# Moving weight loads and projection tiles around the end of an attention stage

**Profiler page.** How to read it: one execution, slowest core, us unless ns; L and a number is a source line. 1 busy time by engine, 2 the same in 40 slices (tenths; PEclk the granted TensorE clock), 3 DMA queues, 4 the chain that set the end, 5 groups by cost and what they waited for, 6 DMA issues and landing times.

```text
span 369.2 us, 5746 instructions
## 1 busy us (share of the span) xinstructions
PE 342.8 (93%) x2196; PEld 314.7 (85%) x2196; DVE 184.7 (50%) x273; ACT 173.7 (47%) x500; POOL 129.7 (35%) x140
## 2 busy tenths in 40 slices
PE   7678999999974696899999999999999999999997
PEld 7466798798864695899999999999999998888886
DVE  3575454453445434498544443269999995000000
ACT  2999667677652564220000222378888883011101
POOL 2597335435254465676433787500000000000000
PEclk9899999999997599899999999999999999999999
DMA  7568252351001210102000032201111001111011
GB/s 261 205 219 254 100 186 108 107 166 33 2 0 51 78 29 28 28 31 58 30 0 2 28 83 61 57 30 28 51 37 28 2 0 45 43 58 57 30 57 57
DMA packets 12279, 25.18 MB, mean 68 GB/s; under 512 B 1622, under 2 KB 1878, under 8 KB 12252
## 3 DMA queue, kind: packets, MB, share of 16 engines
q1 hardware_dynamic: 12240, 24.79, 20.3%
q10 hardware_dynamic: 12, 0.03, 0.0%
HBM read 21.67 MB, written 3.15 MB: 67 GB/s over the span
## 4 chain that ended last, share of the span: by engine, by line
PE 78%; POOL 8%; issue 4%; ACT 4%; DVE 3%; DMA 2%; SPq 0%; POOLq 0%; ACTq 0%
PE psum L410 71%; DMA raw<-weights 2%; PE psum L492 2%; PE psum L466 2%; POOL vn_r L968 2%; DVE vw L633 2%; PE psum L480 2%; POOL a_sb L961 1%; ACT vn_r L805 1%; POOL wv_r L358 1%; POOL rstd L974 1%; PE psum L461 1%; ACT a_sb L757 1%; POOL wu_r L358 1%; ACT u_x L800 0%
## 5 line engine op out<-in xcount | busy, mean ns | idle before, releaser
L410 PE MATMUL psum<-y_r,i_hi 128*128 128x384 f32 x256 | 64.9, 334 | 0.0
L410 PE MATMUL psum<-sg_r,vn_r 128*128 128x384 f32 x288 | 51.7, 341 | 5.0 <-POOL sg_r L358 5.0
L410 PEld LDWEIGHTS psum<-sg_r,vn_r 128*128 128x128 f32 x288 | 51.4, 193 | 5.4 <-POOL sg_r L358 5.4
L410 PE MATMUL psum<-x_r,wu_r 128*128 128x384 f32 x192 | 40.6, 368 | 9.8 <-ACT u_x L787 9.8
L961 POOL TENSOR_TENSOR a_sb<-a_sb,rinv 96x512 f32<-96x512 f32 x32 | 32.6, 1037 | 48.2 <-DVE rinv L596 48.2
L410 PEld LDWEIGHTS psum<-x_r,wu_r 128*128 128x128 f32 x192 | 37.0, 209 | 11.0 <-ACT u_x L787 10.4
L410 PEld LDWEIGHTS psum<-y_r,i_hi 128*128 128x128 f32 x256 | 46.1, 188 | 0.0
L757 ACT ACTIVATE a_sb<-psum,bias 96x128 f32<-96x128 f32 x128 | 44.8, 363 | 0.5
L410 PE MATMUL psum<-y_r,i_lo 128*128 128x384 f32 x128 | 42.8, 334 | 0.0
L883 ACT ACTIVATE y_r<-yw 128x384 fp32r<-128x384 f32 x16 | 8.4, 526 | 67.9 <-DVE yw L698 67.9
L410 PE MATMUL psum<-wv_r,x_r 128*128 128x512 f32 x144 | 35.5, 398 | 1.4 <-POOL wu_r L358 1.4
(11 more groups left out here) (86 smaller groups left out, 581.5 us busy)
## 6 DMA issues: line engine op xcount, KB each, us to landing
raw<-weights SPq DMA_DIRECT2D x37, 256.0 KB, 2.7
qk_sb<-qk SPq DMA_DIRECT2D x16, 448.0 KB, 4.7
v_sb<-v_win SPq DMA_DIRECT2D x16, 256.0 KB, 4.3
result<-ob SPq DMA_DIRECT2D x11, 256.0 KB, 2.0
b_bc<-b_sg SPq DMA_DIRECT2D x1, 384.0 KB, 4.0
result<-ob SPq DMA_DIRECT2D x2, 128.0 KB, 1.7
mask_in<-masks ACTq DMA_DIRECT2D x2, 13.1 KB
g_sb<-g_ln SPq DMA_DIRECT2D x1, 2.0 KB, 2.7
```

Source lines behind the costliest of these rows:

```text
L410: last = nc.tensor.matmul(psum[0:m, bank, 0:n], stat(a, t), mov(b, t), start=(t == 0 and i == 0), stop=(t == tiles - 1 and i == 2))
```

**Starting point.**

- median of 3 runs: 371.62 us (370.39 to 374.22)
- profiled execution: 371.19 us, span 369.2 us
- mean granted TensorE clock: 0.972
- PE busy: 342.8 us (93% of the span), 2196 matmuls
- weight loads on PE: 314.7 us (85%)
- DVE, ACT, POOL busy: 184.7, 173.7, 129.7 us
- moved by DMA: 25.18 MB

**Computes.**

```python
for c in range(nc):                         # 24 chunks of 32 queries, windows of up to 56 keys
    k_full = concat([mem_k, k[l_start:r_end]]); v_full = concat([mem_v, v[l_start:r_end]])
    a = softmax(q_c @ k_full.T / sqrt(64))  # with 8 memory keys in front
    out[c] = a @ v_full
x = out                                     # batch, token, 8 heads * 64 = 512
h = gelu(x @ w_in); u, v = h[..., :512], h[..., 512:]
v_n = (v - mean(v)) / sqrt(var(v) + 1e-6) * g_ln
v_s = einsum('ts,bsd->btd', w_sg, v_n) + b_sg
x = x + (u * v_s) @ w_out
h = relu(x @ w_in2); conv_out = depthwise_conv3(h, conv_w)
out = (h * sigmoid(conv_out)) @ w_out2
```

**Change tried.** It keeps every computation and moves work:

- the attention's scratch leaves the space of w_sg: `qk_sb`, `v_sb`, one `a_sb`, the masks and the small tiles lie in the upper half of `vn_r`, two `a_sb` under `vw`; the mask input goes to w_sg's space. The rings of q/k and of v have 3 places, not 4; `vw` has 4, not 3;
- all nine chunks of w_sg are split within the attention: chunks 1 and 2 on POOL before rows 0 are normalised, chunk 3 before rows 1, and chunk j from 4 on in step j;
- steps 9 and 13 have one projection tile, not two, the tiles behind move up by one or two places, and tiles 18, 19 and 20 stand between the last attend and the last half;
- one mask load goes to SP's queue, ahead of all others, and the masks are converted in two pieces;
- in DVE's order x part 0 comes behind maximum 4, and x parts 2 and 3 before maximum 5; ACT copies x 2 before exponentials 5, and x 3 still after them;
- in the tail the chain of vw tiles is pipelined: DVE takes statistics i before it normalises i-1, POOL takes deviation i+1 before low part i, and ACT's order is written anew.

```diff
-QK_RING, V_RING, A_RING, M_RING = 4, 4, 3, 4
+QK_RING, V_RING, A_RING, M_RING = 3, 3, 3, 4
 WARM_UP, WARM_N = 6, 160
 
 F_FROM = 6
-F_SLOTS = {6: (0, 1), 7: (None, 2), 8: (3, 4), 9: (5, 6), 10: (7, 8), 11: (None, 9), 12: (10, 11),
-           13: (12, 13), 14: (14, 15), 15: (16, 17), 16: (None, 18), 17: (None, 19)}
-F_AFTER = 20
+F_SLOTS = {6: (0, 1), 7: (None, 2), 8: (3, 4), 9: (None, 5), 10: (6, 7), 11: (None, 8), 12: (9, 10),
+           13: (None, 11), 14: (12, 13), 15: (14, 15), 16: (None, 16), 17: (None, 17)}
+F_AFTER = 18
...
-    return ring + [("f", F_AFTER)]
+    return ring + [("f", f) for f in range(F_AFTER, F_LAST)]
...
-EARLY_SG = 5
-C_LATE = C_SG + EARLY_SG
-SPLIT_ATTN = {1: 1, 2: 2, 3: 3, 4: 4, 5: 5, 6: 6, 7: 7, 9: 8, 10: 9, 11: 10, 12: 11, 13: 12}
 POOL_HI = (1, 2, 3)
+SPLIT_BEFORE = {1: 0, 2: 0, 3: 1}
+SPLIT_AFTER = {4: 4, 5: 5, 6: 6, 7: 7, 8: 8, 9: 9, 10: 10, 11: 11, 12: 12, 13: 13, 14: 14, 15: 15, 16: 16}
...
+    first = [("qk", 0), ("chunk", 0), ("qk", 1), ("chunk", 1), ("qk", 2), ("chunk", 2), ("v", 0),
+             ("qk", 3), ("chunk", 3), ("v", 1), ("qk", 4), ("v", 2), ("chunk", 4), ("qk", 5), ("v", 3)]
+    attended_at = {n: i for i in range(ATTN_STEPS) for n in attends(i)}
...
+        events.append((p - QK_RING + 0.2, ("qk", p)))
+        events.append((attended_at[p - V_RING] + 0.9 if p >= V_RING else 0, ("v", p)))
+    for j in range(5, C_O):
+        events.append((SPLIT_AFTER[j - 2] + 1.1 if j - 2 in SPLIT_AFTER else 3.0, ("chunk", j)))
+    return first + [e[1] for e in sorted(events) if e[1] not in first]
...
+        R_VL = R_B + 24 * KB
+        qk_sb = at("qk_sb", R_VL, [P, QK_RING, UQ + UK], F32)
+        v_sb = at("v_sb", R_VL + 10 * KB + 512, [P, V_RING, 2, UB, D], F32)
+        a_sb = [at(f"a_sb{i}", (R_VL + 16 * KB + 512, R_U, R_U + 4 * KB)[i], [P, 2, UB, KEYS], F32)
+                for i in range(A_RING)]
+        mask_b = at("mask_b", R_VL + 20 * KB + 512, [P, MQ + MK], BF16)
+        mask_in = at("mask_in", R_3, [P, MQ + MK], F32)
...
-        vw = at("vw", R_U, [P, 3, HALF_FF], F32)
-        tmp = at("tmp", R_U + 6 * KB, [P, 2, TB], F32)
+        vw = at("vw", R_U, [P, 4, HALF_FF], F32)
+        tmp = at("tmp", R_CONV, [P, 2, TB], F32)
...
-            if C_LATE <= j < C_O:
-                eng.wait_ge(transposed, 2 * NPR)
...
+            sp.dma_start(mask_in[D:D + N_C, :], masks).then_inc(masks_in[1], 16)
...
-                if n == 0:
-                    pe.wait_ge(mask_ok, 2)
+                if n % KT == 0 and n // KT < 2:
+                    pe.wait_ge(mask_ok, 2 * (n // KT + 1))
...
             for i in range(NPR):
-                if i == 4 or i == 5:
-                    x_parts(i - 4)
-                elif i > F_FROM:
+                if i == 5:
+                    x_parts(1)
+                    copy_transposed(3)
+                    invert_sum(4)
+                    x_parts(2)
+                    x_parts(3)
+                    take_max(5)
+                    continue
+                if i > F_FROM:
                     x_parts(i - 3)
                 take_max(i)
                 if i >= 1:
                     invert_sum(i - 1)
+                if i == 4:
+                    x_parts(0)
                 if i >= 2:
                     copy_transposed(i - 2)
-                if i == 5:
-                    x_parts(2)
-                    x_parts(3)
             invert_sum(NPR - 1)
-            statistics(0)
             x_parts(13)
             copy_transposed(14)
+            statistics(0)
+            x_parts(14)
+            copy_transposed(15)
             normalise(0)
             statistics(1)
-            normalise(1)
-            statistics(2)
-            x_parts(14)
-            copy_transposed(15)
-            normalise(2)
-            statistics(3)
-            normalise(3)
-            statistics(4)
             x_parts(15)
-            normalise(4)
-            for i in range(5, B * ST):
+            for i in range(2, B * ST):
                 statistics(i)
-                normalise(i)
+                normalise(i - 1)
+            normalise(B * ST - 1)
...
+                if i >= 4:
+                    act.wait_ge(vn_lo, i - 3)
+                elif i == 0:
+                    act.wait_ge(transposed, 2 * (NPR - 2))
+                elif i == 2:
+                    act.wait_ge(transposed, 2 * (NPR - 1))
+                nc.scalar.activation(vw[:, i % 4, :], v_h[:, i, :], ACT.Gelu_apprx_tanh).then_inc(v_ok, 1)
...
                 elif i == F_FROM:
-                    copy_x(2)
                     copy_x(3)
                 elif i > F_FROM:
                     copy_x(i - 3)
-                if i in SPLIT_ATTN and SPLIT_ATTN[i] not in POOL_HI:
-                    split_hi(act, SPLIT_ATTN[i])
+                if i == 5:
+                    copy_x(2)
+                for j in SPLIT_AFTER:
+                    if SPLIT_AFTER[j] == i:
+                        split_hi(act, j)
                 set_bias(i)
...
+            evict(15)
             gelu_v(0)
-            evict(17)
             copy_x(13)
             gelu_v(1)
+            split_hi(act, 16)
+            evict(16)
+            gelu_v(2)
+            copy_x(14)
             vn_hi_part(0)
-            gelu_v(2)
+            gelu_v(3)
+            evict(17)
             vn_hi_part(1)
+            copy_x(15)
+            gelu_v(4)
             evict(18)
-            copy_x(14)
-            gelu_v(3)
             vn_hi_part(2)
-            split_hi(act, C_LATE)
-            gelu_v(4)
+            gelu_v(5)
             evict(19)
             vn_hi_part(3)
-            gelu_v(5)
-            copy_x(15)
-            split_hi(act, C_LATE + 1)
+            gelu_u(0, 0)
+            gelu_u(0, 1)
             vn_hi_part(4)
             evict(20)
+            gelu_u(0, 2)
+            gelu_u(0, 3)
             gelu_v(6)
-            split_hi(act, C_LATE + 2)
             vn_hi_part(5)
+            evict(21)
             gelu_v(7)
-            evict(21)
-            for d in range(KT):
-                gelu_u(0, d)
+            vn_hi_part(6)
             evict(22)
-            vn_hi_part(6)
             gelu_v(8)
-            split_hi(act, C_LATE + 3)
             evict(23)
             vn_hi_part(7)
             evict(24)
-            vn_hi_part(8)
             for d in range(KT):
                 gelu_u(1, d)
             for i in range(9, B * ST):
                 evict(16 + i)
-                vn_hi_part(i)
+                vn_hi_part(i - 1)
+            vn_hi_part(B * ST - 1)
...
             split_lo(pool, 0)
-            for i in range(NPR + 1):
-                if i >= 1:
-                    normalise_rows(i - 1)
-                if i in SPLIT_ATTN:
-                    if SPLIT_ATTN[i] in POOL_HI:
-                        split_hi(pool, SPLIT_ATTN[i])
-                    split_lo(pool, SPLIT_ATTN[i])
-
+            for i in range(NPR):
+                for j in SPLIT_BEFORE:
+                    if SPLIT_BEFORE[j] == i:
+                        split_hi(pool, j)
+                        split_lo(pool, j)
+                normalise_rows(i)
+                for j in SPLIT_AFTER:
+                    if SPLIT_AFTER[j] == i + 1:
+                        split_lo(pool, j)
+
+            invert_std(0)
             for i in range(B * ST):
-                invert_std(i)
-                if i in (4, 6, 8, 9):
-                    split_lo(pool, C_LATE + (4, 6, 8, 9).index(i))
+                if i + 1 < B * ST:
+                    invert_std(i + 1)
                 vn_lo_part(i)
             for k in range(2 * B * KT):
```

More of the change, by code:

```diff
@@ L201, in build @@
         ob = at("ob", R_RAW, [P, 2, DM], F32)
-        ends = {"attention": R_3 + 34 * KB + 512, "all": R_MISC}
+        ends = {"attention": R_VL + 22 * KB + 768, "all": R_MISC}
         def small(name, shape, used_by="all"):
@@ L224, in build @@
         rinv = small("rinv", [P, M_RING, 2 * UB], "attention")
-        assert ends["attention"] <= R_RAW
+        assert ends["attention"] <= R_D
         bn6 = small("bn6", [P, 2, 6])
@@ L337, in split_hi @@
             eng.wait_ge(w_hi, j)
[L338 to L340 removed]
+            if C_O <= j < C_I2:
                 eng.wait_ge(tile_f, N_F)
@@ L804, in vn_hi_part @@
                 act.wait_ge(vn_ok, i + 1)
-                nc.scalar.activation(vn_r[:, 0, i, :], vw[:, i % 3, :], ACT.Copy).then_inc(vn_hi, 1)
-            for e in range(2):
-                act.dma_start(mask_in[D * e:D * e + N_C, :], masks).then_inc(masks_in[e], 16)
+                nc.scalar.activation(vn_r[:, 0, i, :], vw[:, i % 4, :], ACT.Copy).then_inc(vn_hi, 1)
+            act.dma_start(mask_in[0:N_C, :], masks).then_inc(masks_in[0], 16)
             act.wait_ge(half_ok, 1)
```

36 lines of the change are left out of this document (12 added, 24 removed).

**Forecast.** PE bounds the kernel except from 97 to 149.5 us, where holes and cold clock cost 20.6 us. Spatial product 17.4 us earlier plus 1.6 for its cold start: 371.19 - 19.0 = 352.2 us, range 350.0 to 357.5.

**After the run.** The edit saved 5.2% of the run time.

The changed kernel takes 352.77 us at the median of four runs (351.76 to 354.40), the kernel before, beside it, 371.35 us (370.39 to 374.22). The ratio is 0.948, with a 95% interval from 0.943 to 0.953. The profiled execution was the slowest of the four: 354.4 us, with a span of 352.3 us.

A forecast was written before the change was run, and what follows sets the result against it.

The forecast's parts named there:

- The tail's steps: Step 15 to the spatial product: holes of 0.2 before tile 18 and 1.15 before tile 19, spatial product at 132.1 us.
- rival B: Tail: the chain of vw tiles is slower than reckoned, statistics stretch or normalise waits on POOL; 355.8 us, chance 0.17.
- the two results that the prediction gave: Tail: 352.2 us if normalise 1 keeps its short length beside POOL's small instructions, 353.1 if it stretches.
- Steps 9 and 13: Attention steps left with one u tile: each costs PE about 0.1 us, taken as 0.3 us for both.
- The clean start of the spatial product: Start of the last half: no cold clock, since no tail hole exceeds 1.15 us; gains 1.6 us.
- So the front gives about 0.1 us.: Front, up to tile 1: tile 1 starts at 35.45 us against 35.61 before, a gain of about 0.1 us.
- the bound that the prediction set for it: Front: its effect lies between -0.5 (shorter DVE and ACT handoffs) and +1.8 us (chunk 2 lands at 6.3 us).
- rival C: Front: chunk 2 late (+1.2), and a 1.5 us hole before tile 1 brings cold clock (+1.5); 353.4 to 354.9, chance 0.16.
- The prediction's own sign of being wrong: Wrong if the clock falls in the front, PE has holes between 36 and 98 us, or tile 25 waits for eviction 21.
- All four late splits, their DMA waits and the last wait go: Tail: chunks 13 to 16 split in steps 13 to 16 at no cost, so their waits and the last (4.95 us) go.

The follow-up runs named there:

- the second comparison: The changed kernel once more, unedited, beside the kernel before: 353.67 us at the median of six runs, ratio 0.952.
- the first profile: Profiled execution of the unedited changed kernel when first measured against the kernel before: 354.4 us, tile 1 at 38.04 us.
- the other profile with the front of before: The kernel before with only the pipelined order of the vw chain put in: 371.63 us, ratio 1.000; tile 1 at 33.99 us.
- the second profile: Profile of the changed kernel run again unedited, 353.67 us at the median; tile 1 starts at 36.35 us.
- the filled version: The changed kernel plus 52 unread 96 x 96 identity matmuls in PE's holes of the front: 352.65 us, ratio 0.949.
- late splits with the serial chain: The changed kernel with chunks 13 to 16 loaded after the last attend and the vw chain unpipelined: 6.6 us above the sum of both costs by the medians.
- old slots: The changed kernel with two tiles again in steps 9 and 13 and only tile 20 behind the last attend: 356.54 us, ratio 0.961.
- old orders in the front: The changed kernel with the front order of before on DVE and ACT, new loads and splits kept: 350.96 us, ratio 0.944.

**Why the prediction was right, and where it was off.**

The sum came out: 352.2 us against 352.77 at the median, 353.67 in the second comparison, and 354.4 for the profiled execution. The stretches of that one show how it came about.

```
stretch                                  predicted   measured   difference
start to tile 1                            35.45      38.04       +2.6
tile 1 to step 15                          55.05      55.10       +0.05
step 15 to the spatial product             41.6       41.04       -0.55
from there to the end of the execution    220.1      220.22       +0.1
```

**The tail's steps stood.** Tile 18 waited 0.40 us (0.2 predicted), tile 19 0.77 (1.15), tile 25 not at all; its eviction 21 ended at 124.02, 2.0 us ahead of it (2.4 predicted). No split of a chunk stands behind the attention, and after the first chunk ACT never waits for one. The normalisations met POOL as reckoned, in DVE's and POOL's timelines:

```profile
110.94 0.68 DVE L632 BATCH_NORM_STATS2 bn<-vw 128x6 f32<-128x512 f32 x1
...
111.75 0.52 DVE L638 TENSOR_SCALAR vw<-vw,stats,rstd 128x512 f32<-128x512 f32 x1
...
113.03 1.54 DVE L638 TENSOR_SCALAR vw<-vw,stats,rstd 128x512 f32<-128x512 f32 x1
```
```profile
109.51 0.21 POOL L983 TENSOR_SCALAR var_e<-stats 128x1 f32<-128x1 f32 x1 [2.33 <-DVE stats L633]
...
110.34 1.30 POOL L978 TENSOR_TENSOR vn_r<-vw,vn_r 128x512 fp32r<-128x512 f32 x1
111.92 0.42 POOL L983 TENSOR_SCALAR var_e<-stats 128x1 f32<-128x1 f32 x1 [0.29 <-DVE stats L633]
...
113.01 1.28 POOL L978 TENSOR_TENSOR vn_r<-vw,vn_r 128x512 fp32r<-128x512 f32 x1
```

Normalise 1 (111.75) met only POOL's small ones and took 0.52 us: the short length was the right choice. Normalise 2, beside a low part, took 1.54. Where the two small ones met, POOL's took 0.42 instead of 0.21. The statistics of 110.94 lie wholly beside the low part of 110.34 and took 0.68, and two later ones that do (134.60 and 137.13) took 0.70 and 0.69: they don't stretch. So rival B, the slower chain, had no ground; the trace after decides between the two results that the prediction gave, 352.2 and 353.1, for the first. By the Trainium skill POOL contends for SBUF with a VectorE instruction that uses both read ports ("GPSIMD Engine Reference", "Key points"), as one with a single source may ("VectorE: DVE Perf Modes", "Mode 2×_2P"). This trace agrees, and shows which of the two gets longer: the normalisation beside POOL's long instruction (1.54), POOL's beside the normalisation when it is a short one (0.42).

**Steps 9 and 13** cost what was reckoned, 0.1 to 0.2 us each. After each the chain of waits leads once through maximum, bias, exponentials and the eviction into the next step's first tile:

```profile
86.82 0.38 ACT u_x L791
87.20 0.04 issue
87.25 2.35 PE psum L412 x12
```

**The clean start of the spatial product** gave 1.5 us (217.16 to 215.62), with 1.6 predicted.

**The step that failed is "So the front gives about 0.1 us."** On PE's timeline tile 1 starts at 38.04 in the first profile where it started at 35.39 before: 2.65 us lost, more than the bound that the prediction set for it (1.8), and more still against the 33.99 of the other profile with the front of before. In the second profile it lost 1.0. Even the forecast of 35.45 was no gain by that view, 0.06 us later than before; the 0.1 came from setting it against the 35.61 of the chain.

What was wrong in it is the clock: every length was taken at full clock. The hand-offs were right. POOL normalises rows 0 at 12.38 and rows 1 at 16.28 (12.4 and 16.35 reckoned); the earliest of the nine profiles has tile 1 at 35.42 (35.45); and the filled version is 0.79 late there only by the 0.83 that its own filling holds up attend 3. In the first profile the clock is at 0.52 from 15 to 22 us. Maximum 4 starts at 22.68 there, where the earliest profile has it at 20.86; the copy of x 0 ends at 25.55 and not at 23.6, attend 3 starts at 29.84 and not at 28.4 and takes 1.55 us instead of 0.88, and tile 0, at half clock as well, takes 3.99 instead of 3.02.

The prediction compared single holes: one of 1.35 us was harmless, one of 2.58 was not the earlier trace rows. It took from this that only a hole in front of tile 1 could do harm, and that as rival C. But PE starts earlier in the new front and then waits for q/k, for the exponentials and for POOL close together (1.69, 1.49 and 1.57 us), and for the bank of x 1 before attend 3 (2.20): 6.95 us of holes in 30 us. Rival C was right in kind and had the wrong place: in the first profile there is no hole in front of tile 1, since tile 0 was late and slow and covered it. The prediction's own sign of being wrong, that the clock falls in the front, did come.

That the total came out within 0.6 us is partly luck. The profiled execution is 2.2 us above the forecast, 2.6 lost in the front less 0.55 won in the tail; the median is near it because most executions had a milder front, and in the second comparison it is 1.5 us above.

**The reason given for the tail was too simple as well.** The prediction put nearly all of it on the late loads ("All four late splits, their DMA waits and the last wait go"). In the kernel before they do stand behind the holes of 6.28 and 4.95 us, but the one of 3.31 ends with ACT's wait for normalise 1, before the first late load is even issued. And put back into the changed kernel they cost 2.0 us. The pipelined chain, the places of the tiles and the early splits each cover for the other two: 8.4 us undone one by one, 15.6 together.

What stays open: which of ACT's new order and the fourth `vw` tile gives the last 4.0 us of the tail; what a filling that ends before attend 3 is due would give; and what decides in which execution the clock falls where.

**What to carry to other kernels.**

When several edits remove the same idle time, undoing one at a time understates each, since the others still cover; undo them in pairs before saying which one was worth it. Put a part alone into the old kernel too: it may give nothing until another has gone in. A start-up made earlier is not yet shorter: look at the granted clock of the stretches in which the engine waits often and little, and at more than one execution. A few matmuls without a reader can hold the clock there, but they must end before the wait does: here the last 16 ran over by 0.8 us, about what the clock gave back, and a better order of the other engines gained more. To price one part of a kernel, take the distance between two marks in the trace around it, which leaves out the noise of the rest.

**What the runs showed of the hardware.**

- The length of a hole doesn't decide alone whether the clock falls. In the tail, after long busy work, holes of 1.50, 1.62 and 2.47 us left it at 1.00 and one of 3.21 brought 0.50 for the 3 us that follow; in the front, where PE had waited often, one of 1.55 brought 0.53 until 31.23 us. The stretches behind the holes of 2.47 and 1.50 (late splits with the serial chain), 3.21 (old slots) and 1.55 (old orders in the front):

```profile
126.03:129.10 3.07, 3.01 (x12) 2.17 (x12) 1.15 (x1) 0.47 (x1) 2.90 (x4) 1.00 0.00 0
130.54:136.30 5.76, 5.74 (x24) 4.43 (x24) 1.59 (x4) 4.62 (x10) 4.10 (x7) 1.00 0.11 38
```
```profile
126.53:129.50 2.97, 2.97 (x7) 2.39 (x8) 1.31 (x3) 1.56 (x4) 2.29 (x4) 0.50 0.00 0
```
```profile
27.58:31.23 3.65, 3.65 (x34) 3.14 (x35) 2.04 (x4) 3.62 (x20) 2.40 (x3) 0.53 0.84 310
```

- The same kernel gets its cold stretches at different places in different executions: tile 1 started between 35.42 and 38.04 us in nine profiles of the same front, and ten times of the changed kernel spread over 3.1 us. Filling is not shown to be what makes a time steady: with 52 filling matmuls four times spread over 0.2 us, with 36 five times over 3.2, though the mean clock was 1.00 in four of these and 0.995 in the fifth, and with the old orders and no filling four times over 0.4, at 0.985 to 0.99.
- Matmuls of 96 x 96 in float32, of which nobody reads the result, kept the clock at 1.00 when 52 of them stood in the front's holes: the mean clock was 1.00 in all four executions, where the changed kernel had 0.976 to 0.985.
- DVE's normalisation in SBUF takes 0.54 us alone (the one at 108.06) and 1.54 beside POOL's 128x512 product; beside POOL's 128x1 instruction DVE's takes 0.52 and POOL's goes from 0.21 to 0.42. The statistics stay at 0.68 to 0.70 beside either.
